# Stage 1's output projection in seven products per pair, and a head with separate sums of q and k

### Which function is being tuned?

```
qn = q / (norm(q, axis=1) + 1e-6); kn = k / (norm(k, axis=1) + 1e-6)   # q, k, v: 6016 x 256
s = kn.T @ qn / tau;  a = softmax(s);  x = v @ a                       # a: 256 x 256
h = relu(x @ w_in); x = (h * h) @ w_out                               # stage 1: 256 -> 2048 -> 256
xn = x / sqrt(mean(x * x) + 1e-6) * rms_g
out = (silu(xn @ w_gate) * (xn @ w_val)) @ w_out2                      # stage 2: 256 -> 1536 -> 256
```

### What does the change do?

Seven products per pair, in another scheme (four sums of the weights and four of the activations), are now used in stage 1 too, for 11 of its 12 tiles; the last 384 tokens go first there, as a whole tile without them. Stage 1 works in pairs of chunks: the up-projection runs two pairs ahead, the raw and summed activations are split separately, the seven results fill seven half banks of the PSUM sums, ScalarE copies them out and GpSimd combines them. Stage 2 takes the new scheme over. The square sum of the tile before moves from chunk 7 to pair 3 and into a bank of the up-projection. In the head the sums of q and k are two instructions instead of one, and four groups instead of three have their second row of scores behind the norms. The input buffer is single, and the pieces of the second w_out are split at the end of stage 1, in the place of w_in's product.

```diff
...
-HELD = 3
+HELD = 4
 LAG1, LAG2 = 3, 2
+LAG_PAIRS = 2
 BANKS = 4
-CHUNK_PAIRS = F2 // 2
+PAIRS1, PAIRS2 = F1 // 2, F2 // 2
 HALF_TILE = TILE // 2
-B22, B12, B21, B11, S7, S6, S3, S4, S1 = range(9)
-SPLIT = (B22, B11, S7, S6, S3, S4, S1)
-M5, M4, M3, M2, M7, M6, M1 = range(7)
-L5, L2, L1, L6, L7 = range(5)
+B11, B12, B21, B22 = 0, 1, 2, 4
+T1, T3, T2, T4 = range(4)
+RAW, SPLIT = 3, 7
...
+X, P1, P2, P3, P4, P5, P6, P7 = range(8)
 SLOTS = 4
 PIECE = 768
...
+    def width1(t):
+        return LAST_WIDTH if isinstance(t, int) and t == 0 else TILE
+    def columns1(dram, t):
+        first = TOKENS - LAST_WIDTH if isinstance(t, int) and t == 0 else (t - 1) * TILE
+        return dram[:, :, bass.ds(first, width1(t))]
...
+        right_raw = sbuf("right_raw", [P, 5, HALF_TILE])
+        right_sum = sbuf("right_sum", [P, 2, 4, HALF_TILE])
...
+            def combine(n):
+                m = m_copy
+                pool.tensor_tensor(m[:, P6, :], m[:, P6, :], m[:, P1, :], ALU.add).then_inc(m_folded, 1)
+                pool.wait_ge(m_folded, 2 * n - 1)
+                pool.tensor_tensor(m[:, X:P7 + 1:P7 - X, :], m[:, P5:P7 + 1:P7 - P5, :],
+                                   m[:, P6:P6 + 1, :].to_broadcast([P, 2, HALF_TILE]), ALU.add).then_inc(m_folded, 1)
+                pool.wait_ge(m_folded, 2 * n)
+                pool.tensor_tensor(y_quarters[:, 1:3, :], m[:, X:P7 + 1:P7 - X, :], m[:, P3:P4 + 1, :],
+                                   ALU.add).then_inc(y_combined, 1)
+                pool.tensor_tensor(y_quarters[:, 0:4:3, :], m[:, P1:P7 + 1:P7 - P1, :], m[:, P2:P5 + 1:P5 - P2, :],
+                                   ALU.add).then_inc(y_combined, 1)
+            def combine1(t):
+                pool.wait_ge(y_copied, t + 1)
+                pool.wait_ge(x_stored, 16 * t)
+                combine(t)
...
+                if not known(t, 2):
+                    combine1(t - 1)
                 rms_sums(t - 1)
+                x_low(TILE, t + 1, 1 - buf)
...
+            def even_relu(t, p):
+                s = F1 * t + 2 * p
                 act.wait_ge(pre_ready, s + 1)
-                if not known(s, 2):
-                    act.wait_ge(hidden_done, s - 1)
-                act.activation(act_out[:, f % 2, 0:w], bank[f % BANKS][:, 0:w], ACT.Relu).then_inc(act_done, 1)
+                if known(t, 2) and p == 0:
+                    act.wait_ge(hidden_done, F1)
+                    act.wait_ge(hidden_hi_done, F1)
+                else:
+                    act.wait_ge(even_squared, pair1(t, p))
+                act.activation(act_out[:, 0, :], bank[2 * p % BANKS][:, :], ACT.Relu).then_inc(act_done, 1)
+            def even_square(t, p):
+                s = F1 * t + 2 * p
                 act.wait_ge(act_done, s + 1)
-                if not known(s, SLOTS):
-                    act.wait_ge(hidden_used, s - SLOTS + 1)
-                act.activation(hidden_hi[:, f % SLOTS, 0:w], act_out[:, f % 2, 0:w], ACT.Square).then_inc(hidden_hi_done, 1)
+                if not (known(t, 2) and p == 0):
+                    act.wait_ge(raw_lo_done, pair1(t, p))
+                act.activation(right_raw[:, B11:B12 + 1, :], halves(act_out[:, 0, :]), ACT.Square).then_inc(even_squared, 1)
+            def odd_relu(t, p):
+                s = F1 * t + 2 * p
+                act.wait_ge(pre_ready, s + 2)
+                if known(t, 2) and p == 0:
+                    act.wait_ge(hidden_done, F1)
+                    act.wait_ge(hidden_hi_done, F1)
+                else:
+                    act.wait_ge(odd_squared, pair1(t, p))
+                act.activation(act_out[:, 1, :], bank[(2 * p + 1) % BANKS][:, :], ACT.Relu).then_inc(act_done, 1)
+            def raw_high(s, slot):
+                act.wait_ge(hidden_used, s - 3)
+                act.activation(right_hi[:, slot, 0:RAW, :], right_raw[:, B11:B22 + 1:B21 - B11, :], ACT.Copy).then_inc(raw_hi_done, 1)
+            def sums_high(s, n, slot):
+                act.wait_ge(hidden_used, s - 2)
+                act.wait_ge(right_summed, 3 * (n + 1))
+                act.activation(right_hi[:, slot, RAW:, :], right_sum[:, slot, :, :], ACT.Copy).then_inc(hidden_hi_done, 2)
...
+            def m_out1(t):
                 act.wait_ge(hidden_used, F1 * (t + 1))
-                if not known(t, 1):
-                    act.wait_ge(x_stored, 16 * t)
-                act.activation(y[:, :, 0:w], y_psum[:, buf, :, 0:w], ACT.Copy).then_inc(y_copied, 1)
+                act.wait_ge(x_normalised, DC * t)
+                act.activation(m_copy[:, P1:, :], m_psum[:, 0:7, :], ACT.Copy).then_inc(y_copied, 1)
...
+            def next_pair(t, p):
+                even_relu(t, p)
+                odd_relu(t, p)
+            next_pair(1, 0)
+            even_square(1, 0)
+            def tile1(t, buf, last=False):
+                for p in range(PAIRS1):
+                    s, n, slot = F1 * t + 2 * p, pair1(t, p), p % 2
+                    after = (t, p + 1) if p + 1 < PAIRS1 else (t + 1, 0)
+                    if p == 4:
+                        ss_high(t - 1)
+                    act.wait_ge(odd_squared, n + 1)
+                    act.wait_ge(even_squared, n + 1)
+                    raw_high(s, slot)
+                    if p == 1 and known(t, 2):
+                        y_out1()
+                    elif p == 1:
+                        m_out1(t - 1)
+                    ends = last and p == PAIRS1 - 1
+                    if not ends:
+                        next_pair(*after)
+                    if p == 4:
+                        root(t - 1, bank[0])
+                    if not ends:
+                        even_square(*after)
+                    sums_high(s, n, slot)
+                    if p == 2:
+                        y_square(t - 1)
+                    if p == 3:
+                        x_high(TILE, t + 1, 1 - buf)
...
             for i, (_, _, n) in enumerate(PARTS):
                 dve.wait_ge(qk_squared, i + 1)
-                if i > 0:
-                    dve.wait_ge(sq_summed, i)
-                dve.tensor_tensor(sq_sum[:, :, 0:n, :], sq_sum[:, :, 0:n, :], qk_sq[:, i % SQ_SLOTS, :, 0:n, :],
-                                  ALU.add).then_inc(sq_summed, 1)
-            dve.wait_ge(sq_summed, len(PARTS))
+                for j in range(2):
+                    if i > 0:
+                        dve.wait_ge(sq_summed, 2 * i + j - 1)
+                    dve.tensor_tensor(sq_sum[:, j, 0:n, :], sq_sum[:, j, 0:n, :], qk_sq[:, i % SQ_SLOTS, j, 0:n, :],
+                                      ALU.add).then_inc(sq_summed, 1)
+            dve.wait_ge(sq_summed, 2 * len(PARTS))
             dve.tensor_tensor(sq_sum[:, :, 0, :], sq_sum[:, :, 0, :], sq_sum[:, :, 1, :], ALU.add).then_inc(sq_folded, 1)
...
+            def first_sums(n, slot):
+                raw, total = right_raw, right_sum[:, slot, :, :]
+                dve.tensor_tensor(total[:, T1:T3 + 1, :], raw[:, B12:B22 + 1:B22 - B12, :], raw[:, B11:B12 + 1, :],
+                                  ALU.subtract).then_inc(right_summed, 1)
+            def second_sum(n, slot):
+                dve.wait_ge(right_summed, 3 * n + 1)
+                dve.tensor_tensor(right_sum[:, slot, T2, :], right_raw[:, B22, :], right_sum[:, slot, T1, :],
+                                  ALU.subtract).then_inc(right_summed, 1)
+            def third_sum(n, slot):
+                dve.wait_ge(right_summed, 3 * n + 2)
+                dve.tensor_tensor(right_sum[:, slot, T4, :], right_raw[:, B21, :], right_sum[:, slot, T2, :],
+                                  ALU.subtract).then_inc(right_summed, 1)
+            def raw_low(n, slot):
+                dve.wait_ge(raw_hi_done, n + 1)
+                dve.tensor_tensor(right_lo[:, slot, 0:RAW, :], right_raw[:, B11:B22 + 1:B21 - B11, :],
+                                  f32(right_hi[:, slot, 0:RAW, :]), ALU.subtract).then_inc(raw_lo_done, 1)
+            def sums_low(s, slot):
+                dve.wait_ge(hidden_hi_done, s + 2)
+                dve.tensor_tensor(right_lo[:, slot, RAW:, :], right_sum[:, slot, :, :],
+                                  f32(right_hi[:, slot, RAW:, :]), ALU.subtract).then_inc(hidden_lo_done, 2)
...
+                for p in range(PAIRS1):
+                    s, n = F1 * t + 2 * p, pair1(t, p)
+                    slot = p % 2
+                    dve.wait_ge(act_done, s + 2)
+                    if not (known(t, 2) and p == 0):
+                        dve.wait_ge(right_summed, 3 * n)
+                        dve.wait_ge(raw_lo_done, n)
+                    dve.scalar_tensor_tensor(out=right_raw[:, B21:B22 + 1:B22 - B21, :], in0=halves(bank[(2 * p + 1) % BANKS][:, :]),
+                                             scalar=0.0, in1=halves(act_out[:, 1, :]),
+                                             op0=ALU.max, op1=ALU.mult).then_inc(odd_squared, 1)
+                    dve.wait_ge(odd_squared, n + 1)
+                    dve.wait_ge(even_squared, n + 1)
```

(223 more changed lines are left out.)

496 lines of the change are left out of this document (219 added, 277 removed).

### Where does the old version spend its time?

One profiled execution on the slowest core, in us unless ns is written; L12 is line 12 of the kernel. 1 busy time (PEld: TensorE's weight loads), 2 busy tenths in 40 slices (PEclk: granted clock), 3 DMA queues, 4 the chain that ended last, 5 costly groups with the idle time before them and its releaser, 6 DMA issues.

```text
span 1143.4 us, 15653 instructions
## 1 busy us (share of the span) xinstructions
PE 1138.0 (100%) x5706; PEld 980.6 (86%) x5706; DVE 716.9 (63%) x959; ACT 587.9 (51%) x858; POOL 300.2 (26%) x239
## 2 busy tenths in 40 slices
PE   9999999999999999999999999999999999999999
PEld 8788888888888888888988888888888888888898
DVE  6875666656556555556655766767666676766663
ACT  6765565555565654655644444434444444444443
POOL 0000563553342243243332121112211112111120
PEclk9999999999999999999999999999999999999999
DMA  9610022021011011011020201101011010100000
GB/s 365 253 59 1 1 79 79 1 79 38 1 37 38 1 37 37 0 33 36 3 92 1 69 1 37 38 1 37 0 37 37 0 37 0 37 32 0 19 1 33
DMA packets 21265, 48.10 MB, mean 42 GB/s; under 512 B 1888, under 2 KB 3936, under 8 KB 20832
## 3 DMA queue, kind: packets, MB, share of 16 engines
q1 hardware_dynamic: 20640, 46.93, 11.5%
q10 hardware_dynamic: 576, 0.52, 0.1%
HBM read 35.13 MB, written 12.32 MB: 41 GB/s over the span
## 4 chain that ended last, share of the span: by engine, by line
PE 99%; DVE 0%; ACT 0%; issue 0%; POOL 0%; ACTq 0%; POOLq 0%
PE bank L875 19%; PE bank L876 19%; PE bank L877 19%; PE y_psum L877 8%; PE y_psum L876 8%; PE y_psum L875 8%; PE y_psum L1033 4%; PE y_psum L1032 4%; PE y_psum L1031 4%; PE bank L882 3%; PE bank L887 0%; PE y_psum L1001 0%; DVE q_rnorm L711 0%; ACT y L602 0%; ACT expd L483 0%
## 5 line engine op out<-in xcount | busy, mean ns | idle before, releaser
L744 DVE SCALAR_TENSOR_TENSOR bank<-bank,act_out 128x512 f32<-128x512 f32 (+1 forms) x192 | 131.3, 684 | 198.5 <-ACT act_out L509 198.5
L509 ACT ACTIVATE act_out<-bank 128x512 f32<-128x512 f32 (+1 forms) x192 | 112.7, 587 | 172.0 <-PE bank L877 167.2
L875 PE MATMUL y_psum<-hidden_hi,wo_hi 128*128 128x512 f32 (+1 forms) x432 | 165.1, 382 | 0.0
L877 PE MATMUL y_psum<-hidden_hi,wo_lo 128*128 128x512 f32 (+1 forms) x432 | 165.1, 382 | 0.0
L876 PE MATMUL y_psum<-hidden_lo,wo_hi 128*128 128x512 f32 (+1 forms) x432 | 165.0, 382 | 0.0
L829 DVE TENSOR_TENSOR right_raw<-bank,act_out 128x512 f32<-128x512 f32 x120 | 82.8, 691 | 105.9 <-PE bank L877 92.7
L876 PE MATMUL bank<-x_lo,w_hi 128*128 128x512 f32 (+1 forms) x384 | 147.6, 385 | 0.0
L877 PE MATMUL bank<-x_hi,w_lo 128*128 128x512 f32 (+1 forms) x384 | 147.6, 384 | 0.0
L875 PE MATMUL bank<-x_hi,w_hi 128*128 128x512 f32 (+1 forms) x384 | 147.6, 384 | 0.0
L360 POOL TENSOR_TENSOR x_lo<-x_raw,x_hi 128x512 fp32r<-128x512 f32 (+1 forms) x48 | 65.7, 1388 | 300.8 <-ACT x_hi L479 300.8
L748 DVE TENSOR_TENSOR hidden_lo<-bank,hidden_hi 128x512 fp32r<-128x512 f32 (+1 forms) x192 | 130.6, 680 | 7.9 <-DVE bank L744 0.4
(11 more groups left out here) (136 smaller groups left out, 2193.0 us busy)
## 6 DMA issues: line engine op xcount, KB each, us to landing
x_raw<-vT SPq DMA_DIRECT2D x11, 512.0 KB, 4.3
normalised_x<-y SPq DMA_DIRECT2D x11, 512.0 KB, 3.0
x_raw<-normalised_x SPq DMA_DIRECT2D x11, 512.0 KB, 4.1
outT<-y SPq DMA_DIRECT2D x11, 512.0 KB, 3.0
qk_raw<-q SPq DMA_DIRECT2D x9, 512.0 KB, 8.7
qk_raw<-k SPq DMA_DIRECT2D x9, 512.0 KB, 10.0
win_raw<-w_in SPq DMA_DIRECT2D x4, 512.0 KB, 11.0
qk_raw<-w_out SPq DMA_DIRECT2D x2, 1024.0 KB, 12.4
```

The lines of the kernel that those rows point to most:

```text
L509: act.activation(act_out[:, f % 2, 0:w], bank[f % BANKS][:, 0:w], ACT.Relu).then_inc(act_done, 1)
L744: dve.scalar_tensor_tensor(out=pre, in0=pre, scalar=0.0, in1=act_out[:, f % 2, 0:w], op0=ALU.max, op1=ALU.mult).then_inc(hidden_done, 1)
L875: pe.matmul(out, left[0], right[0], start=start, stop=False)
L877: return pe.matmul(out, left[1], right[0], start=False, stop=stop)
```

### What were the times without the change?

| | |
|---|---|
| median of 3 runs | 1145.38 us (1144.81 to 1145.64) |
| the profiled execution | 1145.22 us, span 1143.4 us |
| busy PE, DVE, ACT, POOL | 1138.0, 716.9, 587.9, 300.2 us |
| chain that ended last | PE 99% |
| granted PE clock | 1.00 of full speed in every slice |

### What was predicted before the run?

TensorE was taken to bound stage 1: tiles from 43.6 to 42.9 us gain 7 to 8 us, less 1 to 2 us at the passage, head at most 1 us either way. Expected 1140 us, between 1130 and 1153.

### What happened to the run time?

The edit cost 9.5% of the run time.

The changed kernel took 1254.71 us (1254.36 to 1255.08, four runs) against 1145.47 us: 1.0955 times as long, with a 95% interval of 1.0936 to 1.0974. Its profiled execution took 1254.42 us, with a span of 1252.6 us. The forecast was 1140 us.

A forecast was written before the change was run, and what follows sets the result against it.

The forecast's parts named there:

- TensorE's 0.20 us per pair: Stage 1: seven products take 2.51 us against 2.71 us, saving 1.6 us per tile, 17.6 us over 11 tiles.
- VectorE and ScalarE waiting for each other: Stage 1: both work in lockstep on one right_raw, extras on different pairs; about 42.5 us a tile instead of 42.0.
- a late square sum: Stage 1, pair 3: behind GpSimd's combining, ScalarE's squares and a GpSimd subtraction, ready about 0.7 us after TensorE asks.
- the price of VectorE's six operations per pair of chunks: Stage 1: estimated from VectorE's like operations at about 4.2 us a pair, its tile about 37 us, under TensorE's 42.
- the 7 to 8 that were forecast: Stage 1: total gain in us, from tiles of 42.9 us, each 0.7 us less than before.
- The passage to stage 2: Between the stages: sums no longer double buffered and w_out's pieces late, a cost of 1 to 2 us.
- The head: Before stage 1: sums on VectorE in twice as many instructions, worth at most 1 us either way.
- The strongest way to the other side: Stage 1: lockstep bubbles 0.2 us per pair above allowance, tile 44.6 us, kernel 1156 us; chance of slower overall 0.27.

### Why was the prediction wrong?

It said that TensorE's 0.20 us per pair would be won, that VectorE and ScalarE waiting for each other and a late square sum would eat a little over half of it, and that a tile of stage 1 would go from 43.6 to 42.9 us, the kernel to 1140 us. The kernel took 1254.71 us.

**The main cause.** The change moved VectorE's inputs from PSUM to SBUF in stage 1, beside a GpSimd that is busy with operations that read SBUF for some 24.6 us of a 51.1 us tile; instructions of both kinds hold each other up. Before, VectorE's two operations per chunk had one input in a PSUM bank, as its groups by form show (busy us, mean ns, idle before):

```profile
L744 DVE SCALAR_TENSOR_TENSOR bank<-bank,act_out 128x512 f32<-128x512 f32 x176 | 122.3, 695 | 185.1 <-ACT act_out L509 185.1
L748 DVE TENSOR_TENSOR hidden_lo<-bank,hidden_hi 128x512 fp32r<-128x512 f32 x176 | 121.7, 691 | 7.1 <-DVE bank L744 0.4
```

After, five of the six per pair have two SBUF inputs. Beside GpSimd the 1024-wide subtraction took 2.31 us instead of 1.22 us, the 768-wide one 2.04 instead of 0.95 us, a 256-wide one 1.26 instead of 0.42 us. With GpSimd's operations, from the sums of the weights to the last tile of stage 1, replaced by memsets of about the same length, which write SBUF and read nothing, the kernel took 1147.8 us instead of 1254.7: some 107 us of the loss of 109 us hang on those reads.

**The step that failed** is the price of VectorE's six operations per pair of chunks, "about 4.2 us", with GpSimd nowhere in it. Their means in stage 1 add up to 0.68 + 0.82 + 0.79 + 0.93 + 1.28 + 1.57 = 6.1 us; with the memsets it is 4.4 us. Eight pairs at 6.1 us and two reciprocals of 1.74 us make 52 us, close to the tile: 573.3 us for the eleven, 52.1 us each, in which VectorE is busy for 547 us and TensorE, partly at half its clock, for 505 us. VectorE, and what waited for it, set the pace of the new stage 1, not TensorE. So 4.2 us is about the price beside a GpSimd that does not read. The trace before did hold a sign of the other price, in stage 2, where GpSimd is busy for 8.4 us of a 47.7 us tile. A 512-wide sum with two SBUF inputs took 0.68 us in one pair of the timeline and 0.863 us in the mean of 60:

```profile
804.25 0.68 DVE L834 TENSOR_TENSOR right_raw<-right_raw 128x512 f32<-128x512 f32 x1
...
L834 DVE TENSOR_TENSOR right_raw<-right_raw 128x512 f32<-128x512 f32 x60 | 51.8, 863 | 0.0
```

From 700 to 1080 us, 40 of these sums ran without GpSimd and took 0.68 to 0.69 us, and 8 ran beside it and took 1.77 to 1.78 us.

The Trainium skill states this effect in "SBUF — State Buffer", section "Who interferes with whom": a VectorE instruction with two SBUF inputs contends with a GpSimd instruction that reads SBUF and not with one that only writes it, and one with at most one SBUF input does not (outside some modes). The runs agree: the 1024-wide subtraction took 2.31 instead of 1.22 us beside additions and multiplications and 1.24 us on average with memsets in their place, and the operation with one input in PSUM took at most 0.69 us, with GpSimd beside it or without. One kind of operation with a single SBUF input was lengthened too: scaling 768 columns of a weight took 0.61 us four times without GpSimd and 1.64 us four times beside a GpSimd subtraction. Whether that is one of those modes no run here shows.

**The square sum** was to come 0.7 us late. It came 3.3 us late in each tile; the chain in front of it runs through VectorE's and GpSimd's slowed work. Behind that stop TensorE was granted 1.2 GHz for 5.7 us. That looks like a cause of its own. But with the square sum early and GpSimd reading for about as long, the wait fell from 36.0 to 4.6 us in total and the kernel took 1269.7 us, TensorE waiting 68.7 us for VectorE's low parts instead. With the memsets the wait is 0.4 us a tile. So the late square sum comes from the reads as well, and taking it away alone wins nothing; what the half clock adds to the loss was not measured by itself.

**What was right** is the rest of the tile. Seven products took 2.51 us as forecast, and without the reads the tile took 42.9 us, the very number. That it fits to the tenth is partly luck: VectorE's pair took 4.4 us there, not 4.2, and the square sum was 0.4 us late, not 0.7. Even then the kernel only came level with the one before, 1147.8 against 1145.0 us in one run each. Set side by side with the kernel before by the same marks, in that run the head gave 1.6 us and stage 1 gave 4.7 us of the 7 to 8 that were forecast; the passage to stage 2 cost 6.4 us more than before, and the rest of stage 2 2.4 us more, which was not taken apart. In the changed kernel two smaller terms were off as well:

- **The passage to stage 2** was put at 1 to 2 us. In the changed kernel, from TensorE's last product of stage 1 to the first copy in stage 2's second tile it takes 60.1 us instead of 53.2: ScalarE waits 5.5 us there (6.9 us with the memsets, 0.3 us before) for the store of the last normalised tile, and TensorE 5.6 us for ScalarE. One part of that can be read: this tile is now 512 wide, where it was the 384-wide one, and each operation in front of the store is longer. The rest of it was not taken apart.
- **The start of stage 1** was not in the sum at all. VectorE's low parts of w_out run beside GpSimd's four sums of the weights; four of them took 1.52 to 2.24 us instead of 0.68 us, and TensorE waited 4.1 us. With the memsets the first tile was done 7.5 us sooner (100.9 instead of 108.4 us), so this loss hangs on the reads too.

**The head** was put at 1 us either way. ScalarE's first high part of w_in's product came at 51.14 instead of 53.04 us, but at the first matmul of stage 1 only 0.3 us of that was left.

**The strongest way to the other side** named 0.2 us per pair of further waiting between VectorE and ScalarE and 1156 us, which lies above the upper end of the forecast, 1153. It doubted how the two engines wait for each other and not the durations, and the durations were what failed.

### What carries over to other kernels?

Before work is moved to VectorE, look where its inputs lie and what GpSimd does meanwhile: an operation with both inputs in SBUF has two prices, one alone and one beside a reading GpSimd, here 1.22 and 2.31 us, and a mean taken from another stage is neither. Such a stage cannot be planned by busy shares: per tile, VectorE's five operations took 30 us with memsets beside them and 43 us beside some 25 us of GpSimd's operations that read. When one engine waits for another once a tile, remove that wait alone before you call it the cause; here the loss just moved to the next wait.

### What did the runs show of the hardware that was not expected?

- VectorE and GpSimd seem to take turns by whole instructions when both read SBUF: a 256-wide subtraction of 0.42 us ended only 0.29 us after a 1.90 us operation of GpSimd and was listed with 1.26 us. GpSimd pays too: the same 512-wide operation with a constant took 1.11 us on average before and 1.90 us after.
- Memsets on GpSimd cost VectorE's operations with two SBUF inputs nothing that shows: 1.24 us for the 1024-wide subtraction with GpSimd busy for 21.1 of 42.9 us.
- A single SBUF input was no safeguard: scaling 768 columns took 0.61 us on VectorE without GpSimd and 1.64 us beside a subtraction of GpSimd, in each of four cases.
- One stop of 3.5 us cost TensorE more than itself: the granted clock was 0.50 for the next 5.7 us, and 21 products took 4.5 us instead of 2.51.
